# Softmax attention and two gated feed-forward layers on one core: earlier first product, moved low parts, later last down steps

## The chip, the core and the metric

One core of a Trainium2 chip runs the whole kernel: TensorE (PE) multiplies, VectorE (DVE), ScalarE (ACT) and GpSimd (POOL) work on its operands and results, and SyncE (SP) issues the transfers. The metric is the device time of one execution in microseconds (us), given as the median of three runs.

## What is computed

```
q, k, v: (8 batches, 8 heads, 576, 64), taken in chunks of 64
scores = q_c @ k_c^T / 8;  attn = softmax(scores);  x = attn @ v_c      # 4608 tokens x 512
layer 1:  x = (silu(x @ w_gate) * (x @ w_val)) @ w_out                  # d_ff = 1536
layer 2:  xn = x / sqrt(mean(x*x) + 1e-6) * rms_g
          out = (silu(xn @ w_gate) * (xn @ w_val)) @ w_out
```

Everything is fp32. The kernel splits every operand of the big products into a high part, rounded to the format TensorE takes (fp32r), and a low part, the rest, and makes three passes of each product: high by high, high weight by low x, low weight by high x (`PASSES`).

## The kernel before

The 4608 tokens are 9 tiles of 512. Tile 0 (the "odd" tile) goes alone through each layer, the other eight go in four pairs per layer. A pair's products are made by a seven-product scheme on 2 by 2 blocks, whose operands are sums of blocks of the weights and of x. A block `n` (96 in all, 12 per pair, one for each 128 of the 1536 features) has seven up steps `i` (`up`, L696, six matmuls each) and, 16 steps behind (`LEFT`), seven down steps (`down`, L727, three matmuls each). What the other engines do for the steps is written out by hand at (n, i): each engine runs the same double loop and does its part there.

The opening. Four units of 128 tokens of attention (units 0 to 3, tile 0) are made first: scores (L625), maximum and subtraction on DVE (`center`), exponential on ACT (`soft_exp`, L1119), row sum (L863), +1e-9 and reciprocal on DVE (`divide`), scaling on POOL for units 0 to 2 (L1387) and on DVE for unit 3, transposes (L641), copies by ACT (`turn`, L1127), product with v (L653). ACT writes the high part of x (`odd_x_high`, L1134), DVE the low part (`odd_x_low`, L876). In between TensorE transposes the identity (`keep_busy`, L769). SP issues q and k of the four units in turn, then `ow_raw` (the first up weights), v, the second `ow_raw`, the first down weights.

Tile 0 in layer 1. A loop of 12 over features `f`: the gate product and the value product of tile 0 (`odd_up`, L737, 12 matmuls each), the down product of the feature before (`odd_down_block`, L759, 12), and for f up to 8 one unit of attention of tiles 1 and 2 (units 4 to 11, `EARLY`). The weights are split where they are used: ACT makes the high half (L1151), DVE (L884) and POOL (L1393) the low ones. Out of the same weights come the block sums for the pairs: POOL sums them (`sum_odd_up`, L1424 to L1429), ACT splits off the high part (`split_prep_hi`, L1165), DVE (L898) or POOL (L1436) the low part (`split_prep_lo`), SP stores them to DRAM (L474). These are the pieces k = 0 to 23, two per f, in a ring of four buffers; a sum waits until the piece four before is stored. Pieces 24 to 107 (down weights of layer 1, all weights of layer 2) are loaded, summed, split and stored during the pairs, at steps that `PREP_STEPS` lists as (load, sum, high, low, store); from `FROM_NORM` (k = 84) on DVE makes the low parts. Pieces 24 to 27 fall into the first two blocks.

Every engine runs its own instructions in order, and so does SP's queue: one that waits holds back all behind it. The last 16 down steps of the pairs are placed between the products of tile 0 in layer 2 (`left_steps`): one behind each k of the first four `odd_up` calls, whose results DVE gathers (`gather`, L982) before and after `odd_product` (L1004).

## Time and profile before

| | us |
|---|---|
| median of 3 runs | 1688.73 |
| lowest, highest | 1686.49, 1689.53 |
| the profiled execution | 1686.93 |
| its span, first to last instruction | 1685.1 |
| around the span | 1.83 |
| TensorE busy | 1663.1 (99%) |
| DVE, ACT, POOL busy | 1175.9 (70%), 862.4 (51%), 851.8 (51%) |

The profile is of one execution. Matmuls overlap in it: a 128x512 matmul is drawn 0.39 us long. "Idle before" counts from the drawn end of the work before to the next start. DMA share is the mean busy share of the 16 DMA engines; on the rows below it goes a little above 1.

### The profile page before, as it was taken

To read this page: it belongs to the slowest core of one execution; us is meant where nothing else is said; L and a number is where in the kernel's file an instruction comes from. 1 tells how busy PE (TensorE), PEld (TensorE's weight loads), DVE (VectorE), ACT (ScalarE), POOL (GpSimd) and SP (SyncE) were. 2 spreads that over 40 slices of the span, in tenths; PEclk is the share of its full clock that TensorE was granted. 3 is DMA by queue.
4 is the path that set the end of the run, shared out by engine and by line. 5 is a ranking of instruction groups with operands and counts; after the bars stand their busy time and mean duration, and the time that the engine had idled before them with its cause. 6 is when DMAs were issued, how large, how long until landed. Compare 5 with 4: busy or idle time off the path is not lost.

```text
span 1685.1 us, 26996 instructions
## 1 busy us (share of the span) xinstructions
PE 1663.1 (99%) x9423; PEld 1358.0 (81%) x9423; DVE 1175.9 (70%) x1700; ACT 862.4 (51%) x1435; POOL 851.8 (51%) x758
## 2 busy tenths in 40 slices
PE   7999999999999999999999999999999999999999
PEld 6777788888888888887888888888888888888787
DVE  6775776976778766977697778766875787565611
ACT  6774666556656666544454445444544444434311
POOL 5786566455455455464746573546354544533100
PEclk9999999999999999999999999999999999999999
DMA  9999998699978988696759775855576556655772
GB/s 322 370 318 341 346 313 281 232 371 323 305 247 310 349 310 285 225 388 228 265 189 372 245 263 197 296 198 197 197 261 222 193 190 238 212 191 188 253 230 76
DMA packets 281126, 443.76 MB, mean 263 GB/s; under 512 B 15136, under 2 KB 171808, under 8 KB 279840
## 3 DMA queue, kind: packets, MB, share of 16 engines
q1 hardware_dynamic: 280992, 442.04, 76.4%
q8 instruction: 76, 1.25, 0.3%
q14 instruction: 58, 0.48, 0.1%
HBM read 352.32 MB, written 89.65 MB: 262 GB/s over the span
## 4 chain that ended last, share of the span: by engine, by line
PE 87%; DMA 4%; SPq 3%; POOL 3%; DVE 2%; issue 2%; ACT 0%; POOLq 0%; DVEq 0%
PE up_b L696 22%; PE up_e L696 15%; PE up_a L696 15%; PE dn_b L727 11%; PE dn_e L727 7%; PE dn_a L727 7%; PE up_a L737 2%; PE up_e L737 2%; DMA prep_raw<-wd_in 2%; DMA wu_kept<-prep 2%; PE att L653 1%; PE att L625 1%; SPq L474 1%; PE att L641 1%; PE dn_a L759 1%
## 5 line engine op out<-in xcount | busy, mean ns | idle before, releaser
L696 PE MATMUL up_b<-x_hi,wu 128*128 128x512 f32 x1152 | 402.7, 390 | 3.9 <-DVE h_odd L933 2.1
L696 PE MATMUL up_e<-x_hi,wu 128*128 128x512 f32 x768 | 274.7, 398 | 0.0
L696 PE MATMUL up_a<-x_hi,wu 128*128 128x512 f32 x768 | 267.7, 389 | 0.0
L982 DVE TENSOR_TENSOR acc<-dn_b,acc 128x512 f32<-128x512 f32 x256 | 176.1, 688 | 120.5 <-PE dn_b L727 119.7
L696 PEld LDWEIGHTS up_b<-x_hi,wu 128*128 128x128 f32 x1152 | 216.5, 188 | 51.4 <-DVE h_odd L933 3.6
L727 PE MATMUL dn_b<-h_hi,wd 128*128 128x512 f32 x576 | 224.5, 390 | 0.8 <-DVE h_lo L966 0.8
L696 PE MATMUL up_b<-x_lo,wu 128*128 128x512 f32 x576 | 224.4, 390 | 0.0
L1221 ACT ACTIVATE gate<-up_b 128x512 f32<-128x512 f32 x96 | 57.4, 598 | 313.2 <-PE up_b L696 313.2
L982 DVE TENSOR_TENSOR acc<-dn_e,acc 128x512 f32<-128x512 f32 x176 | 121.2, 688 | 126.7 <-PE dn_e L727 126.3
L696 PEld LDWEIGHTS up_e<-x_hi,wu 128*128 128x128 f32 x768 | 144.6, 188 | 32.2
L696 PEld LDWEIGHTS up_a<-x_hi,wu 128*128 128x128 f32 x768 | 144.2, 188 | 30.1
L1460 POOL TENSOR_TENSOR h_lo<-h_even,h_hi 128x512 fp32r<-128x512 f32 x48 | 63.9, 1331 | 205.7 <-ACT h_hi L1238 205.7
L1441 POOL TENSOR_TENSOR h_even<-gate,h_even 128x512 f32<-128x512 f32 x96 | 134.2, 1410 | 46.2 <-DVE h_even L938 37.1
L727 PE MATMUL dn_e<-h_hi,wd 128*128 128x512 f32 x384 | 150.2, 391 | 0.4 <-DVE h_lo L966 0.3
L696 PE MATMUL up_e<-x_lo,wu 128*128 128x512 f32 x384 | 150.2, 391 | 0.0
L727 PE MATMUL dn_a<-h_hi,wd 128*128 128x512 f32 x384 | 149.4, 389 | 0.2 <-DVE h_lo L966 0.2
L696 PE MATMUL up_a<-x_lo,wu 128*128 128x512 f32 x384 | 149.5, 389 | 0.0
L1238 ACT ACTIVATE h_hi<-h_sum 128x512 fp32r<-128x512 f32 x192 | 120.0, 625 | 41.9 <-DVE h_sum L950 40.6
L1460 POOL TENSOR_TENSOR h_lo<-h_sum,h_hi 128x512 fp32r<-128x512 f32 x48 | 74.8, 1559 | 104.0 <-ACT h_hi L1238 104.0
L727 PEld LDWEIGHTS dn_b<-h_hi,wd 128*128 128x128 f32 x576 | 108.1, 188 | 23.8 <-ACT dn_b L1244 1.2
L696 PEld LDWEIGHTS up_b<-x_lo,wu 128*128 128x128 f32 x576 | 108.2, 188 | 22.4
L1454 POOL TENSOR_TENSOR h_sum<-h_odd,h_sum 128x512 f32<-128x512 f32 x48 | 63.0, 1312 | 119.7 <-DVE h_odd L944 119.7
(248 smaller groups left out, 3525.9 us busy)
## 6 DMA issues: line engine op xcount, KB each, us to landing
wu<-wu_kept SPq DMA_DIRECT2D x96, 1024.0 KB, 5.6
wu<-wu_kept SPq DMA_DIRECT2D x96, 768.0 KB, 7.2
wd<-wd_kept SPq DMA_DIRECT2D x96, 512.0 KB, 4.8
wd<-wd_kept SPq DMA_DIRECT2D x108, 384.0 KB, 6.6
wu_kept<-prep SPq DMA_DIRECT2D x96, 256.0 KB, 4.6
wd_kept<-prep SPq DMA_DIRECT2D x48, 256.0 KB, 3.7
prep_raw<-wu_in SPq DMA_DIRECT2D x48, 256.0 KB, 6.9
wu_kept<-ow SPq DMA_DIRECT2D x12, 768.0 KB, 5.2
```

The source lines that it names most:

```text
L474: sp.dma_start(to[:, :, places], prep[:, b, :, rows, :].bitcast(fp32).rearrange("p z r n -> p z (r n)"))\
L625: mm = pe.matmul(ps[c][of_chunk(h % 2), cols], q_bufs[b][of_chunk(c), CHUNK * h:CHUNK * (h + 1)], kp_bufs[b][of_chunk(c), CHUNK * h:CHUNK ...
L641: mm = pe.transpose(to, probs[:, m * P:(m + 1) * P], ident[:, :])
L696: mm = pe.matmul(up_ps[BANK_OF[i]][:, :], wu[:, slot, c, wp, W_AT[i], :], (x_hi, x_lo)[xp][:, i, c, :], start=OPENS[i] and c == 0 and z == ...
L727: mm = pe.matmul(dn_ps[BANK_OF[j]][:, :], wd[:, slot, wp, W_AT[j], :], (h_hi, h_lo)[hp][:, j, :], start=OPENS[j] and z == 0, stop=z == 2, ...
L737: mm = pe.matmul(to[:, :], ow[:, slot, k % 2, wp, BLOCK_AT[of], :], (x_hi, x_lo)[xp][:, xi, k % 2, :], start=k == 0 and z == 0, stop=k == ...
L982: dve.tensor_tensor(to, dn_ps[of][:, :], to, ALU.add).then_inc(acc_done, 1)
L1221: act.activation(gate[:, t, :], up_ps[t][:, :], ACT.Silu).then_inc(silu_done, 1)
L1238: act.activation(h_hi[:, j, :], of, ACT.Copy).then_inc(h_hi_done, 1)
L1441: pool.tensor_tensor(h_buf(n, t), gate[:, t, :], h_buf(n, t), ALU.mult).then_inc(h_pool, 1)
L1454: pool.tensor_tensor(h_sum[:, 5, :], h_buf(2 * g + 1, 1), h_sum[:, 2, :], ALU.subtract).then_inc(h_sum_pool, 1)
L1460: pool.tensor_tensor(h_lo[:, j, :], of, h_hi[:, j, :].bitcast(fp32), ALU.subtract).then_inc(h_lo_pool, 1)
```

## The change

It touches five places.

- Opening: k of the first four units is issued from ACT's queue, ahead of everything else that ACT does, and q alone by SP. For units 0 and 1 (`ACT_SUMS`) ACT makes the exponential head by head, eight instructions of 128x64 that also give the row sums, and DVE's sum is dropped. Units 1 and 3 swap PSUM banks. The first product (`first_up`) makes its eight passes on high x first and then its four passes on low x; it waits for all four high parts and for two low parts ahead of the first pass, for all low parts ahead of the ninth. The filling transposes before it go from 20 to 5.
- Tile 0, layer 1: the low parts of pieces 19, 21, 23 (and 25, 27) go from POOL to DVE. ACT makes the high part of piece 2f+3 behind its copies of the unit of attention (`keep_x`) and not ahead of them.
- Start of the pairs: pieces 26 and 27 are loaded at step (0, 0) instead of (0, 2) and (0, 3); the first down weights of the pairs are loaded at (1, 1) instead of (1, 3).
- Pairs: from k = 84 on the low part and the store of the third and the fourth piece of each group come two steps later. The low part of the sixth x operand of a pair (`split_x_lo`, j = 5) goes from the last step of the block before to step 2 of the pair's first block.
- End: the last 16 down steps start two groups of three matmuls later in `odd_up`, stand one behind each group as before, and the last two groups have two each.

```diff
+ACT_SUMS = 2
@@ prep_steps
-            n, at = 0, (2 + e, 5, 7 + e, 8 + e, 10 + e)
+            n, at = 0, (0, 5, 7 + e, 8 + e, 10 + e)
...
-            n, at = PREP_PERIODS[m], ((1, None, 6, 8, 10), (1, 5, 7, 9, 11), (2, None, 8, 9, 11), (2, 8, 9, 10, 12))[nth]
+            late = 2 if k >= FROM_NORM else 0
+            n, at = PREP_PERIODS[m], ((1, None, 6, 8, 10), (1, 5, 7, 9, 11), (2, None, 8, 9 + late, 11 + late),
+                                      (2, 8, 9, 10 + late, 12 + late))[nth]
...
-PREP_LO_ON_DVE = [k % 2 == 0 or k >= FROM_NORM for k in range(len(PREP))]
+PREP_LO_ON_DVE = [k % 2 == 0 or 2 * FC - 6 <= k < FROM_ODD + 4 or k >= FROM_NORM for k in range(len(PREP))]
@@ unit_ps
-                return (att_ps, (up_ps[1], dn_ps[0]), (dn_ps[1], dn_ps[2]), (up_ps[0], up_ps[2]))[u]
+                return (att_ps, (up_ps[0], up_ps[2]), (dn_ps[1], dn_ps[2]), (up_ps[1], dn_ps[0]))[u]
@@ left_steps
-            return [divmod(7 * BLOCKS - LEFT + 4 * part + nth, 7) for nth in range(4 if part < 3 else LEFT - 12)]
+            last = [divmod(7 * BLOCKS - LEFT + nth, 7) for nth in range(LEFT)]
+            behind = [[], []] + [[step] for step in last[:LEFT - 4]] + [last[LEFT - 4:LEFT - 2], last[LEFT - 2:]]
+            return behind[KC * part:KC * part + KC]
@@ block.sync
             for u in range(UNITS):
-                load_qk(u)
+                sp.dma_start(q_bufs[qk_of(u)], q_in[u, :, :]).then_inc(qk_loaded[qk_of(u)], 16)
...
-                    if (n, i) == (1, 3):
+                    if (n, i) == (1, 1):
                         load_down(DOWN_PAIRS)
@@ block.tensor
+            def first_up():
+                passes = [(k, wp, xp) for last in range(2) for k in range(KC) for wp, xp in PASSES if xp == last]
+                pe.wait_ge(odd_x_hi, UNITS)
+                pe.wait_ge(odd_x_lo, 2)
+                for nth, (k, wp, xp) in enumerate(passes):
+                    if nth == 2 * KC:
+                        pe.wait_ge(odd_x_lo, UNITS)
+                    mm = pe.matmul(up_ps[0][:, :], ow[:, 0, k % 2, wp, BLOCK_AT[("11", "21")[k // 2]], :],
+                                   (x_hi, x_lo)[xp][:, ODD_X[0][k // 2], k % 2, :], start=nth == 0, stop=nth == 3 * KC - 1, skip_group_check=True)
+                mm.then_inc(odd_gate, 1)
...
-            keep_busy(att_ps[0][:, 0:P], 20)
-            pe.wait_ge(odd_x_lo, UNITS)
+            keep_busy(att_ps[0][:, 0:P], 5)
...
-                odd_up(0, f, False, None)
+                    odd_up(0, f, False, None)
+                else:
+                    first_up()
@@ block.vector
-                dve.tensor_reduce(row_sum[:, b, :], probs, AX.X, ALU.add).then_inc(sum_done, 1)
-                dve.wait_ge(sum_done, u + 1)
+                if u >= ACT_SUMS:
+                    dve.tensor_reduce(row_sum[:, b, :], probs, AX.X, ALU.add).then_inc(sum_done, 1)
+                    dve.wait_ge(sum_done, u - ACT_SUMS + 1)
...
                     split_prep_lo(2 * f + 2)
+                    if PREP_LO_ON_DVE[2 * f + 3]:
+                        split_prep_lo(2 * f + 3)
...
-                    for j in {1: (0,), 2: (1,), 3: (2,), 4: (3,), 5: (4,), 6: (5,)}.get(i, ()) if f == FC - 1 and q < ALL_PAIRS - 1 else ():
+                    for j in {1: (0,), 2: (1,), 3: (2,), 4: (3,), 5: (4,)}.get(i, ()) if f == FC - 1 and q < ALL_PAIRS - 1 else ():
                         split_x_lo(q + 1, j)
-                    if f == 0 and q and i == 3:
-                        split_x_lo(q, 6)
+                    if f == 0 and q and i in (2, 3):
+                        split_x_lo(q, 3 + i)
@@ block.scalar
+            for u in range(UNITS):
+                act.dma_start(kp_bufs[qk_of(u)], k_in[u, :, :]).then_inc(qk_loaded[qk_of(u)], 16)
             act.wait_ge(consts_ready, 3)
...
+                if u < ACT_SUMS:
+                    for h in range(HEADS):
+                        head = probs[:, CHUNK * h:CHUNK * (h + 1)]
+                        done = act.activation(head, head, ACT.Exp, scale=HEAD_DIM ** -0.5, accum_out=row_sum[:, qk_of(u), h:h + 1])
...
-                    for k in (2 * f + 2, 2 * f + 3):
-                        split_prep_hi(k)
+                    split_prep_hi(2 * f + 2)
                 if 1 <= f <= 2 * UNITS:
                     keep_x(UNITS + f - 1)
+                if f + 1 < FC:
+                    split_prep_hi(2 * f + 3)
@@ block.gpsimd
-                if f + 1 < FC and f < 8:
+                if f < 8:
                     split_prep_lo(2 * f + 3)
...
-                if f + 1 < FC and f >= 8:
-                    split_prep_lo(2 * f + 3)
```

## Rows read from the trace of the kernel before

**Rows 1.** The page, part 1: each engine's busy time, share of the span, instructions.

```profile
PE 1663.1 (99%) x9423; PEld 1358.0 (81%) x9423; DVE 1175.9 (70%) x1700; ACT 862.4 (51%) x1435; POOL 851.8 (51%) x758
```

**Rows 2.** Table by stretch: engines' busy time (instructions), granted clock, DMA share, GB/s.

```profile
0.00:5.00 5.00, 3.25 (x42) 2.84 (x42) 0.00 (x0) 1.59 (x2) 0.88 (x8) 1.00 0.62 196
...
60.00:90.00 30.00, 29.54 (x307) 23.04 (x306) 20.39 (x36) 24.16 (x37) 19.40 (x18) 1.00 1.04 370
...
162.00:164.00 2.00, 2.00 (x6) 1.53 (x5) 0.69 (x1) 1.99 (x3) 2.00 (x3) 0.50 0.73 261
...
164.00:168.00 4.00, 4.00 (x16) 3.12 (x15) 2.32 (x4) 2.00 (x3) 3.51 (x4) 0.84 0.82 199
```

**Rows 3.** Chain of waits, first 20 us: start, duration, what.

```profile
7.76 7.83 DMA ow_raw<-wu_in
...
15.61 1.06 ACT ow L1151
```

**Rows 4.** Timeline, opening: start, duration, engine, line, operation, [idle before <- releaser].

```profile
7.00 0.27 PE L625 MATMUL up_b<-kp,qv 64*64 64x64 f32 x1 [1.29 <-DMA kp<-k_in]
...
7.76 0.42 DVE L853 TENSOR_REDUCE row_max<-up_b 128x4 f32<-128x256 f32 x1 [1.14 <-PE dn_a L625]
...
9.10 0.68 DVE L863 TENSOR_REDUCE row_sum<-qv 128x8 f32<-128x512 f32 x1
...
12.63 0.63 ACT L1119 ACTIVATE early_sets<-early_sets 128x512 f32<-128x512 f32 x1
...
19.51 1.81 POOL L1393 TENSOR_TENSOR ow<-ow_raw,ow 128x512 fp32r<-128x512 f32 x1
...
19.55 2.40 PE L769 MATMUL att<-ident 128*128 128x128 f32 x20
...
19.68 0.38 ACT L1134 ACTIVATE x_hi<-up_a 128x256 fp32r<-128x256 f32 x1 [0.26 <-PE up_e L653]
...
21.08 0.41 DVE L876 TENSOR_TENSOR x_lo<-up_e,x_hi 128x256 fp32r<-128x256 f32 x1
...
21.70 0.48 PE L737 MATMUL up_a<-x_hi,ow 128*128 128x512 f32 x1
...
24.31 0.39 PE L737 MATMUL up_a<-x_hi,ow 128*128 128x512 f32 x1
```

**Rows 5.** Timeline of GpSimd ahead of the sixth feature block.

```profile
66.89 0.73 POOL L1424 TENSOR_TENSOR prep_raw<-ow_raw 128x256 f32<-128x256 f32 x1 [3.31 <-DMA wu_kept<-prep]
```

**Rows 6.** Timeline, the wait ahead of the twelfth feature block.

```profile
128.91 1.29 POOL L1436 TENSOR_TENSOR prep<-prep_raw,prep 128x512 fp32r<-128x512 f32 x1
...
130.16 1.71 POOL L1393 TENSOR_TENSOR ow<-ow_raw,ow 128x512 fp32r<-128x512 f32 x1
...
131.97 0.47 PE L737 MATMUL up_a<-x_hi,ow 128*128 128x512 f32 x1 [1.90 <-issue]
...
134.93 3.45 DVE L923 TENSOR_TENSOR x_lo<-qv,x_hi 128x1024 fp32r<-128x1024 f32 x2
```

**Rows 7.** Timeline, second block of the pairs: last early preparation piece.

```profile
157.67 0.46 POOL L1408 TENSOR_TENSOR prep_raw<-prep_raw 128x128 f32<-128x128 f32 x1 [2.90 <-DMA prep_raw<-wd_in]
...
159.77 0.63 ACT L1165 ACTIVATE prep<-prep_raw 128x512 fp32r<-128x512 f32 x1 [2.70 <-POOL prep_raw L1414]
...
160.94 0.50 PE L696 MATMUL up_b<-x_hi,wu 128*128 128x512 f32 x1 [1.79 <-ACT h_odd L1208]
```

**Rows 8.** Timeline, a late preparation group, and two more TensorE waits.

```profile
760.47 0.85 DVE L898 TENSOR_TENSOR prep<-prep_raw,prep 128x512 fp32r<-128x512 f32 x1 [2.04 <-ACT prep L1165]
...
761.98 0.50 PE L696 MATMUL up_b<-x_hi,wu 128*128 128x512 f32 x1 [1.64 <-DVE h_odd L933]
...
935.56 0.50 PE L696 MATMUL up_b<-x_hi,wu 128*128 128x512 f32 x1 [0.49 <-DVE h_odd L933]
```

**Rows 9.** Timeline, last tile.

```profile
1577.75 0.47 PE L727 MATMUL dn_b<-h_hi,wd 128*128 128x512 f32 x1 [0.78 <-DVE h_lo L966]
...
1593.45 0.69 DVE L1004 TENSOR_TENSOR gate<-up_e,gate 128x512 f32<-128x512 f32 x1
```

More of the change, by code:

```diff
@@ L740, in odd_up @@
                         mm.then_inc(odd_val if val else odd_gate, 1)
-                    if left:
-                        for d, j in left[k:] if k == KC - 1 else left[k:k + 1]:
-                            down(d, j)
+                    for d, j in left[k] if left else ():
+                        down(d, j)
+            def first_up():
[8 more added lines that the diff above has]
+                mm.then_inc(odd_gate, 1)
             def odd_down_block(layer, f):
@@ L769, in keep_busy @@
                     pe.transpose(to, ident[:, :], ident[:, :])
-            keep_busy(up_ps[0][:, 256:384], 10)
+            keep_busy(up_ps[1][:, 256:384], 10)
             for u, r in FIRST_PE:
@@ L774, in _ @@
                 if r == 0 and u < 2:
-                    keep_busy(up_ps[0][:, 256:384], 4 - 2 * u)
+                    keep_busy(up_ps[1][:, 256:384], 4 - 2 * u)
                 if (u, r) == (3, 0):
@@ L780, in _ @@
                     pe.wait_ge(centered, 2)
-                    keep_busy(up_ps[1][:, 256:384], 5)
+                    keep_busy(up_ps[0][:, 256:384], 5)
             pe.wait_ge(odd_x_lo, 1)
-            keep_busy(att_ps[0][:, 0:P], 20)
-            pe.wait_ge(odd_x_lo, UNITS)
+            keep_busy(att_ps[0][:, 0:P], 5)
             for f in range(FC):
@@ L1094, in _ @@
             for f in range(FC):
-                left = left_steps(2 * f) + left_steps(2 * f + 1) if f < 2 else []
+                left = sum(left_steps(2 * f) + left_steps(2 * f + 1), []) if f < 2 else []
                 for at, (d, j) in enumerate(left[:7]):
@@ L1118, in soft_exp @@
                 act.wait_ge(centered, u + 1)
-                act.activation(probs, probs, ACT.Exp, scale=HEAD_DIM ** -0.5).then_inc(att_exp_done, 1)
+                if u < ACT_SUMS:
+                    for h in range(HEADS):
+                        head = probs[:, CHUNK * h:CHUNK * (h + 1)]
+                        done = act.activation(head, head, ACT.Exp, scale=HEAD_DIM ** -0.5, accum_out=row_sum[:, qk_of(u), h:h + 1])
+                    done.then_inc(att_exp_done, 1)
+                else:
+                    act.activation(probs, probs, ACT.Exp, scale=HEAD_DIM ** -0.5).then_inc(att_exp_done, 1)
             def turn(u):
```

## Prediction

> **What bounds the kernel now.** I read the page's busy times first: TensorE is busy 99% of the span [rows 1]. So no other engine's saved work is worth anything by itself; only time in which TensorE stands still, or runs at a lower clock, can be won. The next view is the table by stretch for the clock: it is 1.00 almost throughout, but 0.50 between 162 and 164 us and 0.84 between 164 and 168 us [rows 2]. Then I went through the timeline of TensorE for rows that have idle time ahead of them, and at each asked which engine came last and what that engine had waited for. Twelve matmuls of the first product start between 21.70 and 24.31 us [rows 4], so one starts every 0.24 us while a row is drawn 0.39 us long; an idle time in a row therefore costs 0.15 us more than it says.
>
> What I found are few places. The opening lasts 21.70 us until the first big matmul [rows 4]. In tile 0's stage there is one wait of 1.90 us at 131.97 us [rows 6]. In the second block of the pairs there is one of 1.79 us at 160.94 us, and the stretch at half clock comes right behind it [rows 2, 7]. In the second half stand 1.64 and 0.49 us, both behind VectorE [rows 8], and in the last tile 0.78 us [rows 9]. Between 60 and 90 us TensorE hardly waits, but the DMA engines are full: share 1.04 at 370 GB/s [rows 2].
>
> **Opening.** Three things must be there before the first product: the high and low parts of x, GpSimd's low part of the first weights, and TensorE itself. Before, they came at 21.49 us (x_lo row, 21.08 + 0.41), at 21.32 us (19.51 + 1.81) and with the end of the 20 transposes, right ahead of 21.70 [rows 4]. The change moves all three.
> - The transposes: 20 take about 2.15 us (19.55 to 21.70); 15 fewer are worth 1.6 us. Cover: none is needed, but TensorE then waits for the next of the three.
> - Low parts of x are now needed only behind eight passes, 8 x 0.24 = 1.9 us after the start, so they leave the path. What is needed at the start is the last high part, 19.68 + 0.38 = 20.06 us with one more copy behind it that partly overlaps: some 20.35 us [rows 4].
> - The high parts hang on ACT, and ACT on a transfer: the chain of waits goes from the landing of the second ow_raw at 15.59 us into ACT's split of it at 15.61 us [rows 3], with the copies of x behind it. So the gain of the k queue on this path is what it does to that landing. The DMA engines move 196 GB/s in the first 5 us [rows 2], against 370 later, and the first of these 5 us pass before any issue can land; a second issuing queue can fill only part of that. I take 0.4 us; the bounds are 0 (the same bytes stand ahead of ow_raw) and 1.3 us (the wait for unit 1's k at 7.00 us gone whole [rows 4]).
> - GpSimd: its low part comes behind its scaling of units 0 to 2 and four sums. VectorE, which feeds it, loses two sums of 0.68 us [rows 4]: 1.4 us earlier if ACT's eight pieces are in time, so 21.32 - 1.4 = 19.9 us.
> - The eight pieces: no row shows a 128x64 ACTIVATE. A 128x512 one is 0.63 us, a 128x256 one 0.38 us [rows 4]; the line through both gives 0.19 us for 64 columns, so 1.5 us drawn for eight, against 0.63. The bounds are 0.07 us each (columns alone at that slope: 64 x 0.25/256) and 0.38 us each: 0.5 to 3.0 us. I take 1.5, as overlap shortens it and the extra output lengthens it. Behind unit 0's exponential VectorE has unit 1's maximum and subtraction to do, 7.76 to 9.10 us or 1.3 us in front of `divide` [rows 4], and behind unit 1's the same for unit 2; that hides nearly all of it. At 3.0 us per unit the gain of the dropped sums is gone and 0.3 to 1 us of the opening is lost too.
>
> The start so moves from 21.70 to about 20.0 us: **-1.7 us**, with ends of 0 and -2.3.
>
> The Trainium skill has two sentences on this. "DMA: Bandwidth & Descriptors", section "Issuing engines are not separate DMA queues", says that issuing from a second engine saves only the time the sequencer takes to issue. The rows agree so far (ow_raw takes 7.83 us from issue to landing), and by that rule alone the k queue is worth nothing once the engines are full, which is my lower bound. "ScalarE: Activation LUTs", section "What ACT_TABLE_LOAD costs", gives 186 ns plus 0.83 ns per column, with 93 ns of overlap between neighbours; my estimate from it is 8 x 0.15 = 1.2 us for eight pieces, a little under mine, and the sum would stay.
>
> **Tile 0 up to 120 us.** This stage works as a chain: TensorE's product, VectorE, ACT, the store of the sums, its landing, GpSimd's next sums. The row at 66.89 us shows GpSimd waiting 3.31 us for such a store [rows 5], and its low part of the weights, on which TensorE's next product waits, comes behind those sums. The stores start only when tile 0's stage does, so the earlier start is passed on rather than swallowed; I keep all of it. ACT's reordering takes some waits of TensorE for `keep_x` away, but with the DMA chain this tight I count nothing for them; the high part of piece 2f+3 comes one pair of copies later, under 0.8 us by the 0.38 us rows, and hides in waits like the 3.31 us.
>
> **Twelfth feature block.** TensorE's 1.90 us at 131.97 wait for GpSimd, whose low part of the weights runs 130.16 to 131.87, behind the low part of piece 21 at 128.91 (1.29 us) [rows 6]. That piece, and 19 before it, go to VectorE. The direct gain is 1.29 us; and the store of piece 19 goes out earlier, on which GpSimd's sums wait. New on VectorE: two operations ahead of its own half of the weights, 0.7 us each if alone. So VectorE becomes the next bound there. The wait costs 1.90 + 0.15 = 2.05 us; I take **-1.5**, ends 0 and -2.05. Piece 23 is a third operation on VectorE before the two low parts of x (3.45 us [rows 6]); TensorE has the down product of 12 matmuls as cover.
>
> **Second block of the pairs.** The chain at 160.94: `save_u2` on ACT stands behind the high part of piece 27, that behind GpSimd's sums, these behind the landing at 157.67 [rows 7]. Now pieces 26 and 27 are issued two and three steps earlier, before q, k, v of two units and the stores of tile 0. A step is nine matmuls or fewer, about 2 us, so piece 27 moves by at least 4 us, and 2.9 + 2.7 us of waits on GpSimd and ACT are what it must cover at most together. I count the wait as gone: 1.79 + 0.15 = 1.95 us. With it should go the half clock: 2 us at 0.50 and 4 x 0.16 / 0.50 = 1.3 us of the next four [rows 2] are 3.3 us at half speed, so 1.65 us lost. Together **-3.6**, ends 0 and -3.6. Queued behind the early load on SP, which first waits for the stores of pieces 22 and 23, are q and k of unit 12 and more: the second rival.
>
> **Pairs.** At 761.98 and 935.56 TensorE waits for VectorE's `val2`, which stands behind a low part that waited 2.04 us for ACT [rows 8]. Two steps later that low part no longer stands in the way: -(1.64 + 0.15) and -(0.49 + 0.15), **-2.4**, ends -1.0 (ACT's own wait remains) and -2.5. The store two steps later delays only loads that have several steps of reserve. The sixth low part of x moved by a step or two: I take 0.
>
> **Last tile.** The later down steps give VectorE 1.4 us more ahead of the first ones: 0.78 + 0.15 us at 1577.75 [rows 9] go, and a smaller wait. At the other end the last step needs the fourth gather of its block, which now stands behind `odd_product`, and that waits for the value product: two operations of 0.69 us [rows 9] after it, about 0.9 us of new wait. Net **-0.3**, ends +0.9 and -1.3.
>
> **The sum** is 1.7 + 1.5 + 3.6 + 2.4 + 0.3 = 9.5 us. The profiled execution of 1686.93 us becomes 1677.4; it lies 1.8 us under the median of the runs, 1688.73, so the median becomes 1679.2 us.
>
> **Rivals.**
> - (A) The DMA chain gives the opening's gain back, since 60 to 90 us run at a share of 1.04 [rows 2]. For: GpSimd waits 3.31 us for a landing there [rows 5]. Against: stores begin with the stage, not with the clock. 1679.2 + 1.7 = 1680.9.
> - (B) The early load of pieces 26 and 27 holds SP until 22 and 23 are stored, and the wait moves to unit 12's scores or to the next weights. Then the 3.6 us stay: 1682.8.
> - (C) The small parts fail: the eight ACTIVATEs are at 3 us per unit and VectorE, with three more low parts, holds the twelfth block. 1.7 + 1.5 gone and the last tile at +0.9 instead of -0.3: 1679.2 + 4.4 = 1683.6; with a part of (B) 1686. For: VectorE operations on GpSimd's time stretch, as 3.45 us for two.
> - (D) Slower: the sixth low part of x (1.7 us by the pair of 3.45 [rows 6]) now falls in the first block of a pair, where VectorE also has the sums of h. If it comes too late for its up step, TensorE waits at each of seven boundaries, as at 160.94 with the half clock behind it, 3.6 us at the worst. It decides from 9.5 / 7 = 1.4 us each; at 2 us each the time is 1679.2 + 14 = 1693.2. Against: two steps, some 4 us, lie between.
> - (E) The change does not do what it says, with k issued behind ACT's table load: then the opening gains nothing, as in (A).
>
> **How the numbers follow.** The forecast 0.48, (A) and (E) 0.17, (B) 0.15, (C) 0.13 (half of it mixed with (B)), (D) 0.07. The range takes in the forecast with its ends, (A), (B) and (C) alone: from 1675.0 (opening, twelfth block and last tile at their good ends, 0.6 + 0.55 + 1.0, and 2 us for the spread of the runs) to 1685.5. 0.2% is 3.4 us, about what a measurement of this kernel can tell from no change, so faster means under 1685.3: the forecast, (A), (B) and half of (C), less a little for terms that fail together: 0.80. Same 0.12, slower 0.08.
>
> **What would show it.** The first big matmul at about 20.0 us; the eight ACTIVATEs of unit 0 ending before 8.5 us; the idle time of the twelfth block under 0.7 us and behind VectorE; no stretch at half clock near 160 us and ACT's wait for piece 27 gone; no TensorE wait over 0.5 us near 760 and 930; and a new one of about 0.9 us at the last down step. The prediction is wrong if the half clock is still there, or if a boundary of pairs shows a wait that was not there.

## The result, and the profile after

| | before | after |
|---|---|---|
| median of 17 runs each, same chip (us) | 1688.42 | 1685.81 |
| lowest, highest | 1686.17, 1692.49 | 1683.66, 1688.42 |
| span of the profiled execution | 1685.1 | 1683.3 |

The ratio is 0.9983, 95% interval 0.9977 to 0.9990. That is 2.9 us less, between 1.7 and 3.9: within 0.2% of the time before, where 9.5 us less had been forecast, and just above the range. Below, a ratio is turned into us with 1688.7, so 0.0001 is 0.17 us. "From start to start" is the distance of two matmul starts (0.23 us where nothing is late); the idle time of a row is up to 0.4 us shorter.

TensorE's busy time is as before (1663.1 us [rows 1]). The page of the changed kernel, part 1:

```profile
PE 1663.2 (99%) x9408; PEld 1360.1 (81%) x9408; DVE 1173.9 (70%) x1703; ACT 866.2 (51%) x1465; POOL 848.4 (50%) x753
```

The opening, timeline of the changed kernel (start, duration, engine, line, operation, idle before <- releaser):

```profile
6.95 0.26 ACT L1144 ACTIVATE qv<-qv 128x64 f32<-128x64 f32 x1 [2.72 <-DVE qv L874]
7.11 0.19 ACT L1144 ACTIVATION_READ_ACCUMULATOR qv<-qv 128x1 f32 x1
7.20 0.24 ACT L1144 ACTIVATE qv<-qv 128x64 f32<-128x64 f32 x1
...
18.48 1.79 POOL L1422 TENSOR_TENSOR ow<-ow_raw,ow 128x512 fp32r<-128x512 f32 x1
18.77 0.77 PE L785 MATMUL att<-ident 128*128 128x128 f32 x5
...
20.37 2.08 PE L757 MATMUL up_a<-x_hi,ow 128*128 128x512 f32 x8 [0.83 <-POOL ow L1422]
```

The first product starts at 20.37 us instead of 21.70 [rows 4], behind GpSimd's low part. A piece of the exponential takes 0.24 us from start to start, and a row of 0.19 us that reads the accumulator follows each: eight take 2.0 us, and those of unit 0 end at 9.0 us, not before 8.5.

The twelfth feature block, which answers to [rows 6]:

```profile
123.76 1.83 DVE L916 TENSOR_TENSOR prep<-prep_raw,prep 128x512 fp32r<-128x512 f32 x2
123.94 1.10 POOL L1453 TENSOR_TENSOR prep_raw<-ow_raw 128x256 f32<-128x256 f32 x1 [3.78 <-DMA wu_kept<-prep]
...
128.87 1.76 DVE L941 TENSOR_TENSOR x_lo<-xraw,x_hi 128x1024 fp32r<-128x1024 f32 x1
129.69 2.06 POOL L1422 TENSOR_TENSOR ow<-ow_raw,ow 128x512 fp32r<-128x512 f32 x1
130.55 1.74 DVE L902 TENSOR_TENSOR ow<-ow_raw,ow 128x512 fp32r<-128x512 f32 x1
...
132.35 0.50 PE L742 MATMUL up_a<-x_hi,ow 128*128 128x512 f32 x1 [1.96 <-DVE ow L902]
```

TensorE stands as long as before (2.35 us from start to start, 2.28 before), now behind VectorE. GpSimd, without the low part of piece 21, is hardly earlier: its sums start at 123.94 us, after 3.78 us of waiting for a store (122.92 and 1.39 before), and its own low part takes 2.06 instead of 1.71 us and ends at 131.75 (131.87 before).

The waits of [rows 7] and [rows 8] are gone: in the late group VectorE now waits for TensorE, and TensorE's timeline from 715 to 945 us has no row with idle time. VectorE there:

```profile
760.15 0.69 DVE L951 TENSOR_TENSOR h_odd<-up_b,h_odd 128x512 f32<-128x512 f32 x1 [0.67 <-PE up_b L701]
```

But in the fourth block of the pairs stands a wait that was not there: TensorE's timeline, and the chain of waits that leads to it (start, duration, what):

```profile
194.17 0.74 PE L701 MATMUL up_b<-x_hi,wu 128*128 128x512 f32 x1 [2.77 <-ACT h_odd L1236]
```

```profile
156.85 8.69 DMA wd_kept<-prep
165.66 0.57 SPq L443
...
166.93 0.61 SPq L479
...
174.90 10.43 DMA prep_raw<-wd_in
...
185.40 0.47 POOL prep_raw L1437
...
193.02 0.61 ACT prep L1193
193.64 0.49 ACT h_odd L1236
```

Read from above: SP stands in the load of the pairs' first down weights (L443, now at (1, 1)) until piece 24's store has landed. The stores of pieces 25 to 27 (L479) are queued behind it, so the loads of pieces 28 and on go out at 174.9 instead of 172.6 us, GpSimd sums them late, ACT's high parts come late, and `save_u2` behind them.

The half clock, table by stretch (us, busy time of PE, PEld, DVE, ACT, POOL, granted clock, DMA share, GB/s). [Rows 2] had it at 162 us; here it is gone there, and stands at two other places, 132.8 and 194.3 us, 3.4 us each:

```profile
132.00:134.00 2.00, 1.65 (x5) 1.30 (x6) 2.00 (x3) 0.00 (x0) 1.43 (x1) 0.71 1.09 382
134.00:136.00 2.00, 2.00 (x7) 1.52 (x6) 1.30 (x3) 1.39 (x3) 0.00 (x0) 0.50 1.07 401
...
194.00:196.00 2.00, 1.83 (x5) 1.45 (x6) 1.08 (x2) 2.00 (x6) 1.99 (x3) 0.57 0.85 307
196.00:198.00 2.00, 2.00 (x6) 1.32 (x4) 0.69 (x1) 1.97 (x3) 1.27 (x2) 0.58 0.51 174
```

### The profile page after: what moved, and what is told of

It is laid out like the page before. It is cut to its first block, busy times and chain, and to the rows that moved or that the text cites. A ratio compares the mean times of both kernels' runs of the same rounds, so it can differ in the third digit from the quotient of the medians.

```text
span 1683.3 us, 26995 instructions
## 1 busy us (share of the span) xinstructions
PE 1663.2 (99%) x9408; PEld 1360.1 (81%) x9408; DVE 1173.9 (70%) x1703; ACT 866.2 (51%) x1465; POOL 848.4 (50%) x753
## 4 chain that ended last, share of the span: by engine, by line
PE 89%; DMA 3%; SPq 3%; DVE 2%; POOL 2%; issue 2%; ACT 0%; POOLq 0%; DVEq 0%; ACTq 0%
PE up_b L701 22%; PE up_e L701 15%; PE up_a L701 15%; PE dn_b L732 11%; PE dn_a L732 8%; PE dn_e L732 8%; PE up_a L742 2%; PE up_e L742 2%; DMA wu_kept<-prep 2%; SPq L479 1%; PE att L630 1%; PE att L658 1%; DMA prep_raw<-wd_in 1%; PE dn_a L775 1%; PE att L646 1%
## 5 line engine op out<-in xcount | busy, mean ns | idle before, releaser
L1489 POOL TENSOR_TENSOR h_lo<-h_sum,h_hi 128x512 fp32r<-128x512 f32 x48 | 79.6, 1658 | 105.7 <-ACT h_hi L1266 105.7
L701 PEld LDWEIGHTS up_b<-x_lo,wu 128*128 128x128 f32 x576 | 108.5, 188 | 22.5
```

Source lines behind the costliest of these rows:

```text
L701: mm = pe.matmul(up_ps[BANK_OF[i]][:, :], wu[:, slot, c, wp, W_AT[i], :], (x_hi, x_lo)[xp][:, i, c, :], start=OPENS[i] and c == 0 and z == ...
L1489: pool.tensor_tensor(h_lo[:, j, :], of, h_hi[:, j, :].bitcast(fp32), ALU.subtract).then_inc(h_lo_pool, 1)
```

## The experiments

The theory after the comparison, T1, had four parts: tile 0's transfers swallow the opening's gain; the low parts moved to VectorE make it the bound of the twelfth block and bring the half clock there; the down weights at (1, 1) make the wait at 194 us; the pairs' own edits carry the net gain. Its parts were then built alone, but for two that are named below.

**The down weights back at (1, 3)** (x1_down13), the changed kernel with one edit:

```diff
-                    if (n, i) == (1, 1):
+                    if (n, i) == (1, 3):
                         load_down(DOWN_PAIRS)
```

> The changed kernel, only with the first down weights of the pairs (load_down of block 6) loaded at step (1, 3) again instead of (1, 1). Theory T1 (this load waits on SP's queue for the store of piece 24 to land, 157.5 to 165.7 us, and holds the stores of pieces 25 to 27, so that pieces 28 to 31 come late): the new wait of TensorE at 194.2 us (3.2 us) and the half clock behind it (3.4 us long, 1.7 lost) are gone, pieces 25 and 26 are stored some 6 us earlier, and the time falls by 3 to 4.5 us against the changed kernel: about 1682, ratio to the kernel before 0.9960. Rival R1 (the early loads of pieces 26 and 27 at (0, 0) hold SP, wherever the down weights are loaded): the wait stays, within 0.5 us of 1685.8, ratio 0.998. Rival R2 (the wait goes but one of the same size comes elsewhere in the second to fifth block of the pairs): the wait at 194 us is gone and the time falls by under 1 us.

Measured: 0.9962 (0.9949 to 0.9974), 6.4 us under the kernel before and 3.5 under the changed one (1.2 to 5.9 if the two intervals are taken together). Its timeline, SP's queue and TensorE:

```profile
156.63 3.55 SPq L479 DMA_DIRECT2D wd_kept<-prep  x4
166.26 1.22 SPq L443 DMA_DIRECT2D wd<-wd_kept  x2
...
173.83 1.47 SPq L471 DMA_DIRECT2D prep_raw<-wd_in  x2
...
192.56 0.50 PE L701 MATMUL up_b<-x_hi,wu 128*128 128x512 f32 x1 [0.61 <-ACT h_odd L1236]
```

The down weights themselves go out only 0.6 us later (166.26 against 165.66), since they need piece 24's store in either order; but piece 25's store is now ahead of them too, two pieces' stores are behind them and not three, and piece 28's load goes out at 173.83 instead of 174.90 us. The wait is 1.0 us from start to start, not 3.2, and no half clock follows it; one at 134 us is still there. T1's part holds, R1 and R2 fall.

**The low parts back on GpSimd**: in x2_lo_pool 19, 21, 23, 25, 27 and nothing else; x6_best has the down weights at (1, 3) too; x7_mix has them at (1, 3) and gives back 19, 21, 23 alone.

```diff
-PREP_LO_ON_DVE = [k % 2 == 0 or 2 * FC - 6 <= k < FROM_ODD + 4 or k >= FROM_NORM for k in range(len(PREP))]
+PREP_LO_ON_DVE = [k % 2 == 0 or k >= FROM_NORM for k in range(len(PREP))]
@@ block.gpsimd
+                if f + 1 < FC and f >= 8:
+                    split_prep_lo(2 * f + 3)
```

> The changed kernel, only with the low parts of pieces 19, 21, 23, 25 and 27 on GpSimd again. Theory T1 (the moved low parts stand ahead of VectorE's own half of the twelfth block's weights, and the longer stop there brings the half clock from 162 us to 132 us): no half clock at 132 to 136 us, TensorE waits for GpSimd there as in the kernel before (about 1.9 us idle), and the seed of the first block of pairs is about 1.7 us earlier; the time falls by about 1.5 to 2 us unless the half clock falls due in a later stop: about 1684, ratio 0.9972. Rival R3 (the moved low parts are worth their 1.3 us and the half clock comes from the rhythm of waits, not from them): the half clock stays at 132 us and the time rises by 0.5 to 1.5 us: about 1687, ratio 0.9988. Rival R4 (the half clock comes once in this stretch wherever the first long stop is): it moves to 160 us and the time is within 0.5 us of the changed kernel's.

> The changed kernel with both undone: load_down of block 6 at (1, 3), and the low parts of pieces 19, 21, 23, 25, 27 on GpSimd. Theory T1: both gains add, 4.5 to 6 us under the changed kernel: about 1680.5, ratio 0.9952. If the half clock has to come once after a stop in this stretch (R4) it costs 1.7 us somewhere and the time is about 1682.3, ratio 0.9963. If neither undoing matters (R1 and R3): 1686 or more.

> The changed kernel with load_down of block 6 at (1, 3) and with the low parts of pieces 19, 21 and 23 on GpSimd again, but those of 25 and 27 left on VectorE. Expected by the rows of the kernels with one of both undone: the twelfth block waits for GpSimd (2.3 us from start to start against 3.5), and no wait for the down weights at 172 us (1.9 us where 25 and 27 were GpSimd's). If both hold: 1 us under the kernel with only load_down undone, about 1681.6, ratio 0.9956. If the low parts of 19 to 23 make no difference to the end (the pieces' stores set the second block of the pairs in either case): the same as that kernel, 0.9962.

Measured: x2 0.9983 (0.9974 to 0.9992), x6 0.9968 (0.9956 to 0.9981), x7 0.9963 (0.9950 to 0.9977). x2 has no half clock at 132 us, but the wait at 195 us (3.5 us from start to start) and a stretch at half clock behind it, and it is no faster than the changed kernel: T1's 2 us did not come. x6 and x7 are no better than x1; T1 had asked 0.9952 of x6. x7 waits 1.2 us for down weights at 173 us, where its expectation had none. On top of the changed kernel, then, who makes these low parts can't be told from no change. But x6 differs from x2 in the down weights alone, as x1 does from the changed kernel, and is 2.5 us faster (error some 2.6): the two comparisons together put the edit at about 3 us.

**A later start** (x5_late_start): the changed kernel with 25 filling transposes in place of 5.

> The changed kernel with 25 filling transposes ahead of the first product in place of 5, so that tile 0's stage starts about 2.1 us later. It measures what the start of the first product is worth. Theory T1 (the stage of tile 0 is bound by the landings of its stores from the fourth feature block on, and swallows the start): the first product starts at about 22.5 us, after the fourth feature block TensorE is level with the changed kernel, and the time rises by at most 0.4 us, ratio 0.998 to 0.9985. The rule of the prediction (the stores start only with the stage, so that the start is passed on whole): the time rises by 2.1 us, about 1687.9, ratio 0.9995.

Measured: 0.9989 (0.9980 to 0.9997), 1.0 us above the changed kernel, with overlapping intervals. The first product started at 21.57 us, not at 22.5, as 0.8 us of the transposes fell into its wait. So 1.2 us of start cost 1.0 us: by size the prediction's rule rather than T1's 0.4, but the intervals allow both. In spite of stops of 3.5 and 3.2 us at 135 and 196 us this trace has no half clock. That broke the belief that a stop of some length brings it, and led to the repeats below.

**The opening alone** (x3_opening) and **the pairs' edits alone** (x4_pairs), each on the kernel before:

> The kernel before with only the opening's part of the change: k of the first four units from ACT's queue, row sums of units 0 and 1 by ACT, the swap of PSUM banks, the first product with its high passes first, 5 filling transposes for 20, and the high part of piece 2f+3 behind the copies of the unit. Theory T1 (tile 0's stage is held by its transfers from the fourth feature block on): the first product starts 1.0 to 1.3 us earlier, at 20.4 to 20.7 us, is level with the kernel before by the fourth feature block (50.7 us) and within 0.5 us of it or later at the twelfth (132 us); the time is within 0.7 us of the kernel before, ratio 0.9996 to 1.0004. The prediction's rule (the start is passed on whole): 1.3 us earlier at every feature block and at the end, ratio 0.9992. Rival R5 (the other order on ACT makes the stage of tile 0 slower than before): later than the kernel before from the sixth feature block on, by 0.5 to 1 us at the twelfth, ratio 1.0003 to 1.0006.

> The kernel before with only the part of the change that lies inside the pairs: from piece 84 on the low part and the store two steps later for the third and fourth piece of each group, and the sixth low part of x in the first block of its pair. Theory T1 (these edits alone carry the net gain: 2 to 2.4 us in the second pair of layer 2's preparation and its neighbours, and 0.3 us at each of seven pair boundaries): no difference up to 330 us, then 1 us at the second boundary, 2 to 3 us between 720 and 940 us, 0.3 us at each later boundary, in all 4 to 4.5 us: about 1684.5 on the clock of the first session, ratio 0.9975. The prediction's number for them is 2.4 us, ratio 0.9986. If the edits gain only what another part of the change had lost (they stand behind it in the same buffers): under 1.5 us, ratio 0.999 or more.

One part that the expectation of x3 names is not in its kernel: x3, and so y1 and h_opening below, keep ACT's old order, with the high part of piece 2f+3 ahead of the unit's copies. That order is tested alone nowhere, nor are the low parts of pieces 25 and 27.

Measured: x3 0.9993 (0.9984 to 1.0002), x4 0.9977 (0.9969 to 0.9986), so -1.2 and -3.9 us. x4 is what T1 said, and more than the 2.4 us of the prediction. x3 is at the number of the prediction's rule (0.9992), but its interval takes in T1's as well.

**A lighter load of transfers** under the kernel before (h_before) and under the opening alone (h_opening): of q, k and v of units 5 to 11 only 32 of 128 partitions are loaded, the first of them behind 11 us.

> The kernel before with a lighter load of transfers in tile 0's stage: of q, k and v of units 5 to 11 only 32 of the 128 partitions are loaded (the rest of each buffer holds old data, so this leaves out three quarters of the loads of seven attention units and nothing else; all instructions stay). It is the base for the next kernel. It takes about 4 MB of the 34 MB off the DMA engines between 20 and 120 us. Theory T1 (the stage is held by transfers): waits of the stage shrink, up to the bound by TensorE, and the twelfth feature block starts 0.5 to 2 us earlier than 131.97. If transfers do not hold the stage: the same start within 0.2 us.

> The kernel with only the opening's part of the change, with the same lighter load (of q, k, v of units 5 to 11 only 32 of 128 partitions are loaded). To be read against the kernel with the lighter load alone. Theory T1 (full DMA engines swallow the opening's gain): with the lighter load 0.7 us or more of the 1.3 us survive at the eighth feature block and at the end. If something else swallows it (GpSimd's or VectorE's order of work in the stage): again level with its base by the fourth to sixth feature block.

Measured: 0.9964 (0.9952 to 0.9977) and 0.9972 (0.9962 to 0.9982). So transfers do hold tile 0's stage: 6 us are won, TensorE reaches the twelfth block at 129.4 us (131.97 to 135.04 in the six traces with the old opening and the full load), and the stop there is 0.9 instead of 2.3 us. But the opening gains nothing more with them (h_opening is ahead of h_before by 0.5 us in the traces at the twelfth block, and not at all in the times). In both pairs of traces the third feature block starts level: 40.00 and 39.97 us, 40.04 and 40.06. So less traffic behind the opening does not bring its lead back. Rows from the opening alone show where it went:

```profile
15.70 1.06 ACT L1174 ACTIVATE ow<-ow_raw 128x1024 fp32r<-128x1024 f32 x1 [1.19 <-DMA ow_raw<-wu_in]
```

```profile
21.45 1.30 POOL L1422 TENSOR_TENSOR wd<-wd_raw,wd 128x512 fp32r<-128x512 f32 x1 [1.66 <-ACT wd L1180]
...
25.85 1.79 POOL L1416 TENSOR_TENSOR ow<-ow_raw,ow 128x512 fp32r<-128x512 f32 x1
27.60 1.75 POOL L1459 TENSOR_TENSOR prep<-prep_raw,prep 128x512 fp32r<-128x512 f32 x1
```

```profile
25.81 0.69 DVE L899 TENSOR_TENSOR ow<-ow_raw,ow 128x512 fp32r<-128x512 f32 x1
26.42 1.77 DVE L913 TENSOR_TENSOR prep<-prep_raw,prep 128x512 fp32r<-128x512 f32 x1
28.11 1.78 DVE L905 TENSOR_TENSOR wd<-wd_raw,wd 128x512 fp32r<-128x512 f32 x1
29.82 0.68 DVE L1019 TENSOR_TENSOR gate<-up_e,gate 128x512 f32<-128x512 f32 x1
```

ACT waits 1.19 us for the second `ow_raw`, which lands at 15.67 us, no earlier than before (15.59); its last copies of x stand behind that, and so does its split of the down weights, at 20.31 us (20.23 before), for which GpSimd waits. And two of VectorE's three low parts take 1.77 instead of 0.69 us while GpSimd works, so that its gate product starts at 29.82 us, as in the kernel before (29.85). The Trainium skill, "SBUF — State Buffer", section "SBUF: two separate sides", has VectorE (with two inputs in SBUF) and GpSimd take a shared port pair as a lock for a whole instruction; these durations agree.

This is one trace, and the others differ. In the changed kernel's own the second `ow_raw` landed at 14.82 us, ACT's split of the down weights started at 19.45 us, the gate product at 29.05 and the third block at 39.22 us: there the lead was kept up to that block, as in x7 (15.10, 19.73, 29.34 and 39.49). In x2, x6 and h_opening the landing was as early (14.99 to 15.07), but the granted clock was 0.50 between 16 and 18 us and the split started at 20.3 to 20.4. Over all traces the landing is at 15.2 us on the mean of ten with k on ACT's queue (14.82 to 15.67) and at 15.6 on the mean of seven without (15.40 to 16.00).

**GpSimd's low part behind that gate product** (y1_pool_after), on the opening alone:

```diff
             def split_prep_lo(k):
                 hi, lo, raw = prep_buf(k)
                 pool.wait_ge(prep_hi, k + 1)
+                if k == 1:
+                    pool.wait_ge(odd_mult, 1)
```

> The kernel with only the opening's part of the change, and one wait more: GpSimd's low part of piece 1 (27.6 to 29.35 us there, beside three low parts of VectorE that take 0.69, 1.77 and 1.78 us in 25.8 to 29.9) waits until VectorE has made its first gate product. Nothing is left out. Theory T2, new (the opening's gain is gone by the third feature block because the two engines that feed TensorE were not earlier: GpSimd's chain hangs on ACT's split of the down weights at 20.3 us as before, and VectorE's low parts take 1.78 instead of 0.69 us beside GpSimd's, so that its gate product starts at 29.82 us as before, 29.85): with the wait VectorE's low parts of 0.69 us are back, its gate product starts 1 us or more earlier (28.2 to 28.8 us), the stop of TensorE at 36.0 us shrinks by 1 us or more from 2.11, and the third feature block starts at about 39.0 us instead of 39.97. T1 (transfers swallow the gain): VectorE's gate product earlier or not, the fourth feature block starts at 50.3 us as before and the end does not move. By both, the time may stay within 0.05% of the kernel without the wait (ratio 0.9993), since the stage's later half is held by transfers.

Measured: 0.9997 (0.9989 to 1.0006). VectorE's rows:

```profile
27.86 0.68 DVE L905 TENSOR_TENSOR wd<-wd_raw,wd 128x512 fp32r<-128x512 f32 x1
28.46 0.68 DVE L1019 TENSOR_TENSOR gate<-up_e,gate 128x512 f32<-128x512 f32 x1
```

The gate product is 1.4 us earlier, the third feature block starts at 39.28 instead of 39.97 us, and the stop at 36 us is 1.66 instead of 2.11 (less than the 1 us that T2 asked for). So T2 is right that VectorE's gate product holds the lead back there; but the fourth block starts at 51.6 us, after a stop of 2.1 us, and the time is no better.

**Both kernels traced again**, unchanged:

> The changed kernel once more, unchanged, for a second trace. What is asked: do the two stretches at half clock (132 and 194 us) and the new wait at 194 us come back in another execution? The wait at 194 us belongs to the order of SP's queue by T1 and must be there within 0.3 us (3.2 us from start to start). The half clock: if each edit sets its place, it is at the same two places again; if it only follows stops of TensorE by chance, one or both are gone or elsewhere, and the blocks behind are up to 3.4 us earlier.

> The kernel before once more, unchanged, for a second trace. If the half clock at 162 us belongs to its wait at 160.94 us it is there again; if it follows stops of TensorE by chance it is gone or elsewhere (in the kernel with the late pieces alone, whose instructions up to 330 us are the same as these, it stood at 52 and 134 us). The waits themselves at 131.97 and 160.94 us are expected again within 0.5 us.

after_again, an execution of 1689.9 us, longer than any of the 17: the wait at 197.5 us is 3.7 us from start to start (T1 had asked for 3.2 within 0.3), and half clock is back at both places, from 135.4 us for 3.4 us and from 196.8 us for 6.8 us. before_again: table by stretch:

```profile
134.00:136.00 2.00, 2.00 (x6) 1.57 (x5) 1.30 (x3) 1.66 (x3) 0.85 (x1) 0.50 1.08 387
...
162.00:164.00 2.00, 1.91 (x9) 1.54 (x9) 0.15 (x1) 1.79 (x3) 2.00 (x3) 1.00 1.00 325
```

The half clock of the kernel before is at 134 us this time, not at 162, and the wait of 2.2 us at 160.94 [rows 7] is down to about 0.5; in its place 1.2 us at 174 and 1.7 us at 195 are waited. In a single wait, then, two executions of one kernel differ by as much as the edit was to bring.

**The rest of the parts, each alone** on the kernel before: the early loads of pieces 26 and 27 (z1_early), the low parts of 19, 21, 23 on VectorE (z2_lo_dve), the last 16 down steps (z3_tail).

```diff
-            n, at = 0, (2 + e, 5, 7 + e, 8 + e, 10 + e)
+            n, at = 0, (0, 5, 7 + e, 8 + e, 10 + e)
```

> The kernel before with one edit: pieces 26 and 27 are loaded at step (0, 0); the first down weights of the pairs stay at (1, 3) and all low parts where they were. The prediction gave this edit 1.95 us for the wait in the second block of the pairs and 1.65 us for the half clock. Theory T1: the wait (2.0 us from start to start in the kernel before, 2.1 to 2.4 in the other traces without this edit) is gone and nothing of over 1 us comes in its place up to the fourth block but a wait of some 1 us at 192 us that the other kernels with it show, so 1 to 2 us are gained, ratio 0.9990 to 0.9994. The half clock is no part of it: it may stand behind any stop. Rival (the early loads hold q, k, v of unit 12 and more, the prediction's case B): the transposes of unit 12 at 168 us wait 2 us or more longer than 1.5 us and nothing is gained, ratio 1.000.

> The kernel before with one edit: the low parts of pieces 19, 21 and 23 on VectorE. The prediction gave it 1.5 us (the wait of 2.28 us ahead of the twelfth feature block down to 0.8). Theory T1 (they stand ahead of VectorE's own half of the twelfth block's weights): the wait is 2.3 to 3.5 us long, so nothing is gained there, or up to 1.2 us lost; ratio 0.9997 to 1.0007. By the prediction: 0.9991.

> The kernel before with one edit: the last 16 down steps later among the products of tile 0 in layer 2. The prediction gave it -0.3 us (two waits of 0.95 and 0.36 us from start to start at 1578 us gone, a new one of about 0.9 us at the last step). By the trace of the changed kernel: the old two are gone, new ones of 1.09 us near 1592 us and 0.39 us near 1579 us are there, so from the last pair's seed to the end it takes 127.2 us as before (127.3): ratio 0.9998 to 1.0002, everything ahead of 1570 us unchanged but for the scatter of the first stages.

Measured: z1 0.9992 (0.9982 to 1.0003), z2 1.0008 (0.9999 to 1.0017), z3 0.9998 (0.9989 to 1.0007). In z1 the wait of 2.2 us at 161 us is gone, but one of 2.0 us from start to start comes behind it, for the down weights, against T1's "nothing of over 1 us": rival (B) had named this place. In z2 TensorE waits 2.9 us from start to start for VectorE:

```profile
173.27 0.50 PE L727 MATMUL dn_a<-h_hi,wd 128*128 128x512 f32 x1 [1.59 <-DMA wd<-wd_kept]
```

```profile
133.24 1.75 DVE L884 TENSOR_TENSOR ow<-ow_raw,ow 128x512 fp32r<-128x512 f32 x1
...
135.04 0.50 PE L737 MATMUL up_a<-x_hi,ow 128*128 128x512 f32 x1 [2.54 <-DVE ow L884]
```

**The traces side by side.** Marks are starts in each timeline: the product of the eleventh feature block; the stop ahead of the twelfth, from start to start; from that block's start to ACT's copy of `up_a` into `up_b` in block 5 of the pairs (217.75 us in the kernel before), and from there to the same copy in blocks 37, 56 and 95 and to the end. Half clock at the very end of a trace is left out.

| kernel | 11th | stop | 12th to 5 | 5 to 37 | 37 to 56 | 56 to 95 | to end | half clock at |
|---|---|---|---|---|---|---|---|---|
| before | 121.6 | 2.3 | 85.8 | 503.2 | 276.2 | 560.8 | 127.3 | 162 |
| before_again | 122.9 | 2.3 | 86.7 | 503.2 | 276.2 | 560.7 | 127.3 | 134 |
| z3 (tail) | 122.5 | 2.3 | 86.1 | 503.2 | 277.8 | 560.8 | 127.2 | 16, 162 |
| x4 (pairs) | 124.2 | 2.3 | 85.6 | 502.6 | 272.8 | 559.9 | 127.3 | 54, 135 |
| z1 (early loads) | 123.6 | 2.3 | 84.0 | 503.2 | 275.8 | 560.7 | 127.3 | none |
| z2 (low parts) | 124.2 | 2.9 | 85.2 | 502.9 | 275.7 | 561.1 | 127.3 | 16, 136 |
| x3 (opening) | 121.9 | 2.3 | 85.3 | 503.2 | 274.9 | 560.8 | 127.3 | none |
| y1 | 123.1 | 2.3 | 84.9 | 503.2 | 276.4 | 560.7 | 127.3 | none |
| after | 121.9 | 2.4 | 88.5 | 502.6 | 272.8 | 559.9 | 127.2 | 133, 195 |
| after_again | 123.2 | 3.5 | 90.7 | 502.6 | 273.1 | 559.9 | 127.2 | 135, 197 |
| x5 | 123.3 | 3.5 | 86.3 | 502.6 | 272.8 | 559.9 | 127.2 | none |
| x2 | 122.4 | 2.3 | 88.7 | 502.6 | 273.1 | 559.9 | 127.2 | 15, 196 |
| x1 | 121.3 | 3.5 | 84.9 | 502.6 | 273.0 | 559.9 | 127.2 | 134 |
| x6 | 122.3 | 2.3 | 84.7 | 502.6 | 273.8 | 559.9 | 127.2 | 15 |
| x7 | 122.6 | 2.3 | 86.4 | 501.7 | 272.8 | 559.9 | 127.2 | 134 |

The right half repeats to 0.1 us in most columns and shows the pairs' edits: 0.6 us (5 to 37), 3.4 (37 to 56, from the kernel before to x4; on the means 3.1, as the kernels without them reach from 274.9 to 277.8) and 0.9 (56 to 95), 4.9 us in all; and the tail, 0.1 us. The left half scatters. The eleventh block starts at 123.2 us on the mean of six traces with the old opening (121.6 to 124.2) and at 122.3 on the mean of eight with the new one and its 5 transposes (121.3 to 123.2): 0.8 us earlier, with a standard error near 0.5. "12th to 5" has a mean of 88.6 us in the four with the down weights at (1, 1), 85.0 in the four with the early loads and (1, 3), and 85.7 in the seven with neither. Half clock has a part in these: each stretch of 3.4 us costs 1.7. With them taken off, the three means are 86.0, 84.2 and 84.4 us, so 1.9 us of the 3.6 between the first two is the wait itself and the rest half clock.

## Why the prediction was wrong, step by step

| term | predicted | alone, by the times | by the traces |
|---|---|---|---|
| opening | -1.7 | -1.2 (-2.7 to +0.3) | -0.8 at the eleventh block |
| twelfth block | -1.5 | +1.4 (-0.2 to +2.9) | stop 2.9 instead of 2.3 |
| second block: early loads | -3.6 | -1.4 (-3.0 to +0.5) | -0.7 |
| second block: down weights at (1, 1) | 0 | +3.5 (after less x1) | +3.6, of it 1.7 half clock |
| pairs | -2.4 | -3.9 (-5.2 to -2.4) | -4.9 |
| last tile | -0.3 | -0.3 (-1.9 to +1.2) | -0.1 |
| sum | -9.5 | -1.9 | after: -2.9 measured |

The sum by the times is within the error of its six terms of what was measured. Of the six only the pairs and the down weights are clear of no change; ACT's new order and the low parts of pieces 25 and 27 are in no row.

- **The step that failed** is the second block of the pairs. The working costed the early loads alone and asked what is queued behind them; the other edit at the same place, the down weights two steps earlier, got no term. It holds SP until piece 24's store has landed (8.69 us in the chain) with three pieces' stores behind it, and costs 3.5 us by the times. The early loads alone bring 1.4 us by the times, not 3.6: the wait at 161 us goes, and one for the down weights comes. Rival (B) had the mechanism, a load on SP that waits for a store, and the place of z1's new wait, but not the load that cost most, and it let the gain vanish where there was a loss.
- **The half clock** was counted as 1.65 us won with the wait at 160.94. It does not belong to that wait: before_again has it at 134 us, z3, with the same code up to 1570 us, at 162, x3 and y1 nowhere. From one trace it should have had a term of 0 and 1.7 us in the range.
- **Twelfth block.** That VectorE would be the next bound was right, the size was not. Low parts were put at 0.7 us "if alone", and beside GpSimd's work they are not: in the changed kernel those of pieces 20 and 21 take 1.83 us together, and VectorE's own half of the weights 1.74 us. GpSimd gains 0.1 us, not 1.29, as its sums start later. With the low parts on VectorE the stop is 2.4 to 3.5 us; the idle time was to be under 0.7 and is 1.96.
- **Opening.** The start came at 20.4 to 20.8 us in the kernels with 5 transposes, not 20.0. Eight pieces took 2.0 us, not 1.5; GpSimd's low part ended at 20.27 us in the changed kernel, not 19.9, as it took 1.79 us; in x3, where it took 1.27, it ended at 19.79 and TensorE waited for the last high part of x. The second `ow_raw` landed 0.35 us earlier on the mean, and 0.4 had been taken. "Passed on rather than swallowed" is not refuted (0.8 us at the eleventh block), but in five of the seven full-load traces with 5 transposes and no added wait the third block starts within 0.2 us of before, partly by that landing and partly by the engines. How much of the 1.2 us is real stays open.
- **Pairs.** The direction was right, the term too small. The two waits are worth 1.9 and 0.8 us between the kernel before and x4, near the 1.8 and 0.6 taken, though they vary from trace to trace (the one near 761 us is 0.9 to 2.7 us from start to start in the nine traces without the edits). What was missed is the sixth low part of x, taken as 0: it is worth 0.3 us at each of six boundaries, 1.7 us. Rival (D), the slower case, did not occur. One boundary does show a wait that was not there, 0.8 us from start to start at 530.97, but one of 0.7 us at 334.11 is gone for it.
- **Last tile.** The new wait is there, 1.1 us from start to start at 1591.30 for some 0.9 expected, and the old one of 1.2 us is gone; net 0.1 us by the traces.

x1, the changed kernel with the down weights back at (1, 3), beats both kernels: 0.9962 against the kernel before.

## What to carry to other kernels

When a load moves forward on a queue, write down which event it waits for and every store that then stands behind it, for each moved load and not only for the largest; here one load of two steps earlier ate about half of what the other edits had won. Where a stage is bound by transfers or holds a stop of TensorE, take at least two traces of the kernel before a stop or a stretch at half clock in it becomes a term of a sum. A low part of 128x512 on VectorE beside a busy GpSimd can cost 1.7 us, not 0.7.

## What was not expected of the hardware

- The place of the half clock differs from one execution of a kernel to the next. All 15 traces of the table have a stop of 2.3 to 3.5 us ahead of the twelfth block, and in 7 half clock follows it; of the four with a stop of 3.2 to 3.7 us at 194 to 198 us three have one there. Over the 17 runs of the changed kernel the mean granted clock went from 0.996 to 1.000. The Trainium skill, "TensorE: Matmul & The Clock Gate", section "The HAM clock gate", has the activity watched over a window that runs free of the program, which would make it a matter of phase; no run here tested that.
- ACT with a sum output shows one row of 0.19 us more per piece, partly overlapped: 0.24 us from start to start for 64 columns.
- Tile 0's stage ends up to 2.5 us apart in kernels with the same code there (twelfth block at 131.97 us in the kernel before, 134.51 in x4).
